# Other PSUM banks for one of two products, two masks moved ahead of two scans, and a product split in two

### What does this kernel compute?

```python
for t in range(S):      # B, H, S, D = 4, 8, 768, 40
    kt, vt, rt = (k[:, :, t], v[:, :, t], r[:, :, t])
    wt, at, bt = (w[:, :, t], a[:, :, t], b[:, :, t])
    y[:, :, t] = np.einsum('bhd,bhde->bhe', rt, state)
    Sa = np.einsum('bhde,bhe->bhd', state, at)
    state_decay = state * wt[:, :, None, :] - np.einsum('bhd,bhe->bhde', Sa, bt)
    state = state_decay + np.einsum('bhd,bhe->bhde', vt, kt)
```

### Which lines change?

The second of the two parts of the u-r-v product goes to `p_t` instead of `p_u`, and no longer waits for the mask of the first part. `make_m`, which writes `p_t` next, now waits for the masks instead of for the copies of the transposed u and v. On VectorE both masks stand ahead of both scans, where before one scan stood ahead of the first mask and another ahead of the second. `make_y` is called once for each part, and each call waits for the mask of that part alone.

```diff
             def mask_ruv(n, part):
                 dve.wait_ge(pe_ruv, 2 * n + part + 1)
                 wait_pos(dve, pe_y, n)
-                masked(ruv[:, part, :, :, :], p_u).then_inc(ruv_masked, 1)
+                masked(ruv[:, part, :, :, :], (p_u, p_t)[part]).then_inc(ruv_masked, 1)
...
                 if i >= 0 and valid(i + 1):
                     next_g(i + 1)
+                if valid(i):
+                    mask_ruv(i, 0)
+                    mask_ruv(i, 1)
                 if valid(i + 3):
                     decay_after(i + 3)
-                if valid(i):
-                    mask_ruv(i, 0)
-                if valid(i + 3):
                     decay_whole(i + 3)
-                if valid(i + 3):
                     decay_before(i + 3)
-                if valid(i):
-                    mask_ruv(i, 1)
                 if valid(i + 1):
                     mask_m(i + 1)
...
                 else:
                     pe.wait_ge(ut_copied, 2 * n + 2)
-                    go()
-                    pe.wait_ge(ruv_masked, 2 * n + 1)
                 go()
                 for hh, half in by_parity(8 * part, 8 * part + 8):
                     at = 512 * (hh % 2) + C * (4 * half + hh % 8 // 2)
                     for slot in (half, 1 - half):
-                        last = mm(p_u[own(slot), at:at + C], uv_t[lanes(hh % 2), turned(half, hh), slot, :],
+                        last = mm((p_u, p_t)[part][own(slot), at:at + C], uv_t[lanes(hh % 2), turned(half, hh), slot, :],
                                   r_t[lanes(hh % 2), :, turned(half, hh), :])
...
                 wait_pos(pe, m2_copied, n)
                 go()
-                wait_pos(pe, ut_copied, 2 * n)
+                wait_pos(pe, ruv_masked, 2 * n)
                 go()
...
-            def make_y(n):
-                pe.wait_ge(ruv_masked, 2 * n + 2)
-                go()
-                for hh, half in each():
+            def make_y(n, part):
+                pe.wait_ge(ruv_masked, 2 * n + part + 1)
+                go()
+                for hh, half in each(8 * part, 8 * part + 8):
...
             def add_gr(n):
                 wait_pos(pe, gn_copied, n)
-                pe.wait_ge(pe_yv, n + 1)
+                pe.wait_ge(pe_yv, 2 * n + 2)
...
                 if valid(i):
-                    make_y(i)
+                    make_y(i, 0)
+                    make_y(i, 1)
```

### What did one profiled run look like?

How to read it: one execution, slowest core, us unless ns; L and a number is a source line. 1 busy time by engine, 2 the same in 40 slices (tenths; PEclk the granted TensorE clock), 3 DMA queues, 4 the chain that set the end, 5 groups by cost and what they waited for, 6 DMA issues and landing times.

```text
span 2438.1 us, 53109 instructions
## 1 busy us (share of the span) xinstructions
PE 2254.7 (92%) x22288; PEld 2047.0 (84%) x22288; DVE 739.3 (30%) x1165; ACT 444.3 (18%) x723; POOL 474.0 (19%) x684
## 2 busy tenths in 40 slices
PE   1688888867999999999999999999999999999999
PEld 1688787856888888889999999999999999999998
DVE  6455644211222222152222222222222222222222
ACT  0121212211222222111111111111111111111111
POOL 2434442205322222432030020110200300300000
PEclk9988988977999999889999999999999999999999
DMA  3455544312000000101010010010100100100000
GB/s 78 95 107 94 110 90 92 61 37 60 19 13 13 17 4 0 40 23 34 0 48 0 2 45 0 17 30 0 38 10 0 47 0 0 39 0 0 11 22 32
DMA packets 216458, 81.01 MB, mean 33 GB/s; under 512 B 181120, under 2 KB 200576, under 8 KB 216320
## 3 DMA queue, kind: packets, MB, share of 16 engines
q1 hardware_dynamic: 160016, 71.10, 12.2%
q10 hardware_dynamic: 56304, 7.87, 2.0%
HBM read 66.34 MB, written 12.58 MB: 32 GB/s over the span
## 4 chain that ended last, share of the span: by engine, by line
PE 74%; issue 13%; POOL 5%; DVE 3%; DMA 2%; SPq 2%; ACT 1%; ACTq 0%; POOLq 0%; DVEq 0%
PE pair L1625 32%; PE pair L1637 29%; PE pair L1335 12%; POOL h_lo L720 3%; DVE ruv L998 1%; DMA stage<-in_moe_w_dram 1%; SPq L422 1%; DVE q_ex L958 0%; PE pair L1606 0%; POOL tt L674 0%; DMA a_raw<-in_a_T_dram 0%; ACT uv_s L785 0%; POOL tt_tmp L669 0%; DVE x_bk L993 0%; PE pair L1427 0%
## 5 line engine op out<-in xcount | busy, mean ns | idle before, releaser
L1637 PE MATMUL pair<-e_dn,h_hi 128*128 128x320 f32 x3072 | 681.2, 309 | 6.0 <-DVE h_lo L1252 6.0
L1625 PE MATMUL pair<-x_hi,e_up 128*128 (+1 forms) x1920 | 627.0, 392 | 0.0
L1637 PEld LDWEIGHTS pair<-e_dn,h_hi 128*128 128x128 f32 x3072 | 530.2, 188 | 36.2 <-issue 6.9
L1252 DVE SCALAR_TENSOR_TENSOR h_lo<-pair,h_hi 128x512 fp32r<-128x512 f32 x384 | 265.5, 692 | 961.6 <-ACT h_hi L927 961.3
L1637 PE MATMUL pair<-e_dn,h_lo 128*128 128x320 f32 x1536 | 475.1, 309 | 0.0
L1625 PE MATMUL pair<-x_lo,e_up 128*128 (+1 forms) x1152 | 454.5, 395 | 0.0
L927 ACT ACTIVATE h_hi<-pair 128x512 fp32r<-128x512 f32 x384 | 229.9, 599 | 1147.8 <-PE pair L1625 1147.8
L1625 PEld LDWEIGHTS pair<-x_hi,e_up 128*128 128x128 f32 x1920 | 361.6, 188 | 66.3
L1637 PEld LDWEIGHTS pair<-e_dn,h_lo 128*128 128x128 f32 x1536 | 288.8, 188 | 0.0
L1625 PEld LDWEIGHTS pair<-x_lo,e_up 128*128 128x128 f32 x1152 | 217.0, 188 | 33.7
L639 POOL CAST e_up<-stage 128x512 fp32r<-128x512 f32 x48 | 29.4, 613 | 860.6 <-PE pair L1637 831.9
(11 more groups left out here) (153 smaller groups left out, 2132.9 us busy)
## 6 DMA issues: line engine op xcount, KB each, us to landing
stage<-in_moe_w_dram SPq DMA_DIRECT2D x96, 128.0 KB, 2.6
stage<-in_moe_w_dram SPq DMA_DIRECT2D x64, 160.0 KB, 2.9
w_ext<-in_w_T_dram SPq DMA_DIRECT2D x48, 80.0 KB
w_chk<-in_w_dram SPq DMA_DIRECT2D x16, 240.0 KB, 3.1
x_raw<-in_b_T_dram SPq DMA_DIRECT2D x24, 160.0 KB
x_raw<-in_k_T_dram SPq DMA_DIRECT2D x24, 160.0 KB
a_raw<-in_a_T_dram SPq DMA_DIRECT2D x24, 160.0 KB
uv_s<-in_v_dram ACTq DMA_DIRECT2D x48, 80.0 KB, 3.3
```

The source lines that it names most:

```text
L1252: dve.scalar_tensor_tensor(out=h_lo[:, fc % 2, :], in0=h_bank[fc % 4][:, :], scalar=0.0, in1=h_hi[:, fc % 2, :].bitcast(F32), op0=ALU.max, ...
L1625: last = pe.matmul(bank[:, :], weights[:, wt, cols], x[:, xt, at], start=(i == 0), stop=(i == len(parts) - 1))
L1637: last = pe.matmul(acc_bank[j][:, 0:DM], h[:, fc % 2, cols], weights[:, part, fc, :], start=(fc == 0 and i == 0), stop=(fc == chunks - 1 a ...
```

### How fast was the old version?

| what | value |
|---|---|
| time, median of 3 | 2429.74 us (2424.62 to 2445.13) |
| the profiled execution's own time, span | 2439.78 us, 2438.1 us |
| TensorE matmul busy over the span | 2254.7 us (92%) |
| VectorE busy over the span | 739.3 us (30%) |
| ScalarE, GpSimd busy over the span | 444.3 us, 474.0 us |
| recurrent stage, 300 to 340 us: TensorE, VectorE busy | 33.42 us, 17.93 us of 40 |
| recurrent stage, 300 to 340 us: granted TensorE clock | 0.83 |

### Faster or slower?

New time over old: 0.9939, so faster.

The change made the kernel faster by 0.6%: 2426.84 us (median of 20 runs, 2412.58 to 2441.87) against 2441.51 us (20 runs, 2424.62 to 2454.68), a ratio of 0.9939 with a 95% interval of 0.9918 to 0.9960. The forecast was 2413 us, 17 us under the 2429.74 us known then, and its range ended at 2427; the measured difference is 14.7 us, and 2426.84 lies 0.16 us inside that range.

A forecast was written before the change was run, and what follows sets the result against it. The prediction took the recurrent stage to be bound mostly by TensorE, with VectorE's masks and scans on its chain. Gains of 16 and 4 us made 20, taken as 17, off 2429.74 us: 2413 us, between 2403 and 2427.

The forecast's parts named there:

- the sum: Recurrent stage: 16 us from eight chunks with scans plus 4 us from the last three, 20 us, taken as 17.
- That TensorE would no longer wait for the masks: Each chunk: the second part starts after the transposes, at 376.36 not 377.31; both masks are done by about 379.0.
- That y's earlier start would shorten eight chunks by 2.0 us each: Eight chunks with scans: y starts about 2.0 us earlier in each, 16 us together.
- one other chunk bound by a transfer: One chunk waits instead for the transfer that lands at 269.92 us; it was given nothing.
- 3 us of the sum taken off for transfers in early chunks: Early chunks share the DMA queue with weight loads; their transfers may take back some gain: 20 us becomes 17.
- That the last three chunks would give 1.3 us each: Last three chunks, without scans: the chain passes through the first mask alone; about 1.3 us each, 4 us together.
- That the scans might end after the mask of m is wanted: VectorE: scans end too late by 2 us in nine chunks, nothing saved: about 2448 us; slower by over 1%: 0.04.
- the under 1 us to spare: VectorE, chunk shown: both scans after the masks end near 384.2 us, VectorE needed about 385.0.

The follow-up runs named there:

- the one with the largest filler: Kernel before with 48 unread matmuls added in each of TensorE's two waits for the masks in every chunk: 2478.04 us, 1.0168 times before (1.0136 to 1.0201).

### Why was the prediction right about the time, and for what reason?

The time and the direction were right; the reason given for them was for the most part not, so the fit of the time is in good part luck. The absolute 2413 us was built on a median of three runs, 2429.74 us, where twenty runs gave 2441.51, and the measured 2426.84 lies just inside the range's end of 2427. The difference, 14.7 us against 17, came close because a gain from the clock, which the sum did not have, came in where shorter waits had been counted.

**The main cause is TensorE's clock.** With the masks' waits taken away, TensorE spent about 61 us of the recurrent stage (twelve chunks, numbered from 0) at 1.2 GHz in place of 108 (granted clock 0.93 over 433.5 us, 0.88 over 450.0). The same matmuls took 363.0 us of busy time in place of 383.6, while its idle time rose from 66.4 to 70.5 us. Before, in chunk 8, the engine did 1.18 us of work in 2 us at the wait for the first mask and 0.65 at the second, and the clock fell to 0.50 between them. The durations agree: y, 64 matmul records in each chunk, took 2.93 to 3.64 us before and 1.99 to 2.83 after, together 41.7 and 26.0 us, which is 15.7 of the 20.6 us of busy time. The product behind the new waits for a transfer went the other way, from 29.2 to 34.8 us. The prediction had no term for the clock: it took y at the 3.64 us of its row and moved only its start.

Three things support it beyond one profile. In the kernel before, with every wait for a mask kept, 8 and 10 unread matmuls in the two waits of seven chunks raised the mean clock of the runs from 0.960 to 0.965; the time was 0.9973 of before (0.9946 to 1.0000). In its profile five of these seven chunks took 1.99 to 2.08 us for y, although in four of them a wait of 0.86 to 1.12 us for the mask still stood ahead of it; so what the wait costs behind it can be taken away without the wait. This support is direct for y and thin for the whole time: 12 and 20 matmuls in the same chunks raised the clock to 0.966 and gave no gain (1.0000, 0.9967 to 1.0034), since their own work outlasts some waits. Second, runs of one and the same kernel differ in clock, and their time follows it: of 29 runs of the kernel before, the five with a mean clock of 0.955 or 0.956 took 2438.7 to 2447.9 us, the three from 0.963 to 0.964 took 2426.9 to 2435.2, and the one at 0.965 took 2425.6. Third, a straight line through the runs of all the kernels but the one with the largest filler, with one slope and a level for each kernel, has a slope of -2.0 us for each 0.001 of clock. The kernel after had 0.9662 on average and the kernel before 0.9588 to 0.9599 in three sets of runs, which is worth 13 to 15 us by it. At equal clock the change leaves no gain: about 4 us longer than those 29 runs. These sets were taken apart from the runs of the kernel after; the clock of the 20 runs of before that were timed beside it is not on record.

The Trainium skill says in "TensorE: Matmul & The Clock Gate", Part 1, that the throttled clock is the default and activity releases it, and that there are two levels, 1.2 and 2.4 GHz. The trace agrees: in the kernel before, in chunk 8, the granted clock was 0.50 in the two microseconds with 0.65 us of work, and 1.00 after the engine had been busy without a break from 422 to 426 us. The same part of the Trainium skill warns that recorded clock events can be unreliable and should be cross-checked; here the 3.64 and 2.23 us that the last y, equal work, took before and after did that.

**That TensorE would no longer wait for the masks: right.** These waits fell from 27.9 us in 22 waits to 0.5 in one.

**That y's earlier start would shorten eight chunks by 2.0 us each, with one other chunk bound by a transfer and 3 us of the sum taken off for transfers in early chunks: wrong, and this is the step that failed.** The nine chunks with scans gave 7 us in place of 16. Chunks 1 to 5 took 188.6 us before and 192.6 after (1.7 of it a wait for a load of v at the end). In chunks 1 to 4, and in chunk 7, TensorE reached the next product earlier and waited there 4.4 to 6.7 us for the transfer of the triangular solve's result: 42.2 us in six waits against 15.0 in two. Of each sum, about 14.5 us is the start-up before the first chunk. I took the one chunk in which the chain showed this transfer for the only one that had it near; the others had it close behind, and 3 us was too little for them. Chunks 1 to 5 took 188.6 to 196 us in every kernel but the one with the largest filler. The loop that holds them contains the solve on GpSimd and SyncE's issues: in the kernel after, with two loads of SyncE moved out of it, SyncE's 49.8 us of waits for VectorE's check vanished, its waits for the solve grew from 53.1 to 104.3 us, and the kernel was not faster.

**That the last three chunks would give 1.3 us each: too small.** From 428.1 to the end took 103.7 us before, and from 421.5 to the end 94.2 after: 9.5 us in place of 4. The chain of the last of them had gone through both masks, not the first alone. The clock stood at 0.95, 0.90 and 0.85 in them before and at 0.95, 1.00 and 1.00 after. So the stage gave 16.5 us in place of the sum's 20: 7 where the sum had 16, and 9.5 where it had 4.

**That the scans might end after the mask of m is wanted (the prediction's way to a longer time): it happened in four of the nine chunks, and cost TensorE no wait.** In chunks 0, 5, 6 and 8 the mask came 1.5, 1.5, 1.2 and 0.1 us after its product, right behind the second scan, so the under 1 us to spare was not there; TensorE had other products to run and did not wait for this mask. In the chunks with a wait for the transfer VectorE was idle ahead of it, in chunk 7 for 6.83 us.

**Which part of the change did it.** The VectorE order alone gave 0.9980 of before (0.9958 to 1.0003), the other banks with the divided y alone 0.9972 (0.9945 to 0.9999), all together 0.9939. The middle values add up to most of the whole, but each interval ends at or just beside 1, so which half is the larger is not shown.

**What stays open.** The fillers changed two things at once, the clock and TensorE's work, so what the clock alone is worth in time is not measured apart. One profile of a stage is not a mean: with only SyncE's two loads moved, the kernel before showed a stage of 440.0 us in place of 450.0, and yet was no faster over its 12 runs (1.0007, 0.9983 to 1.0031). The shares of clock and idle time are those of one execution; the means of the clock and the times of the runs carry the verdict. Of the 16 us by which the stage ended earlier in the profile, 12 reached the end of the span; the code after it is the same.

### What carries over to other kernels?

Where matmuls alternate with short waits, read the granted clock together with the waits: the cost of a pause can lie in what runs at half speed behind it (here, beside two pauses of 0.82 and 1.67 us, all of 420 to 426 us), and removing the pause then pays there more than in the wait itself, while a pause that only moves elsewhere takes its slow stretch along. Before a wait is priced at its length, look what would end last without it, in every repetition and not only where the chain already shows it. And when only the clock is in question, unread matmuls that fit into the wait are a cheap test, but they must be sized by a row of the same form.

### What did the runs show that I had not expected?

- Executions of one kernel spread by up to 0.010 in mean granted clock and 22 us in time (0.955 to 0.965, 2424.8 to 2447.9 us), on one chip in one session. A change of half a per cent can't be read from three runs.
- The 48 filler matmuls are 96 records and took 3.02 us, 31 ns a record, while the 64 records of the u-r-v product with the same operands took 1.16 us, 18 ns each, both at a granted clock of 1.00. In the code the filler pairs each half of the input partitions with one half of the output partitions, the product with both. No run tested whether that is the cause; a row is a safe price only for a product of the same arrangement.
- Filling the waits in all twelve chunks raised the clock as much as the change did (0.9666) and gave nothing in time (0.9991, 0.9970 to 1.0013). Leaving out the five chunks that gain nothing did not help at the same sizes (1.0000); smaller sizes did by the middle value (0.9973, 0.9946 to 1.0000), so the size seems to count more than the place.
